# The last output tile of an attention, soft-MoE and MLP chain: own staging buffer, tile-by-tile last steps, two store queues

### What does this kernel compute?

```python
def _moe2_ref(x, w_in, w_out):          # x: 2304 x 512, w_in: 512 x 2048, w_out: 2048 x 512
    h = x @ w_in
    g = np.where(h >= 1, h, np.where(h <= -1, 0.0, (h + 1) ** 2 / 4))
    return (g @ w_out).astype(np.float32)
# x = moe(attention(pool(q), k, v)); moe ends in c @ slot_out, and the kernel
# folds slot_out @ w_in into w_stack, so that h = c_stack.T @ w_stack
```

### What does the change do?

The last output tile (n = 17) gets a buffer `o_last` at the address of `g_hi0`, which the last group doesn't use. In the last group, steps 14 and 15 are done for tile 0, then for tile 1, then for tile 2, and no longer step by step over all tiles. SyncE's queue sends the first half of the last tile, ScalarE's queue the second.

```diff
@@ -141,6 +141,7 @@
     o_stage = [at(f"o_stage{i}", [P, DM], 61952 + 4 * DM * i) for i in range(2)]
     wo_raw = at("wo_raw", [P, NF, DM], 66048)
     wo_lo = at("wo_lo", [P, NF, DM], 66048, F32R)
+    o_last = at("o_last", [P, DM], 98816)
     g_hi = [at(f"g_hi{i}", [P, NF, GW], 98816 + (2 * i) * NF * GW * 4, F32R) for i in range(2)]
     g_lo = [at(f"g_lo{i}", [P, NF, GW], 98816 + (2 * i + 1) * NF * GW * 4, F32R) for i in range(2)]
 
@@ -247,6 +248,14 @@
             eng.wait_ge(piece_loaded[place_of(p)], 16 if p < PLACES else 32)
 
         HALF_BLOCK = BANK // 2
+
+        rows = out.rearrange("(b s) d -> b s d", b=B)
+
+        def out_rows(n, h):
+            b, g = (2 * n + h) // NT, (2 * n + h) % NT
+            if g < 8:
+                return rows[b, 0:4 * P, :].rearrange("(p t) d -> p t d", t=4)[64 * (g % 2):64 * (g % 2) + 64, g // 2, :]
+            return rows[b, 4 * P:SQ, :]
 
         def ht_bank(half):
             return 6 if half == 0 else 0
@@ -424,18 +433,12 @@
                 load_w_out(i)
 
 
-            rows = out.rearrange("(b s) d -> b s d", b=B)
-            for n in range(TT):
+            for n in range(TT - 1):
                 sp.wait_ge(out_drained, n + 2)
                 for h in range(2):
-                    blk = 2 * n + h
-                    b, g = blk // NT, blk % NT
-                    src = o_stage[n % 2][64 * h:64 * h + 64, :]
-                    if g < 8:
-                        dst = rows[b, 0:4 * P, :].rearrange("(p t) d -> p t d", t=4)[64 * (g % 2):64 * (g % 2) + 64, g // 2, :]
-                    else:
-                        dst = rows[b, 4 * P:SQ, :]
-                    sp.dma_start(dst, src).then_inc(stored[n % 2], 16)
+                    sp.dma_start(out_rows(n, h), o_stage[n % 2][64 * h:64 * h + 64, :]).then_inc(stored[n % 2], 16)
+            sp.wait_ge(out_drained, TT + 1)
+            sp.dma_start(out_rows(TT - 1, 0), o_last[0:64, :]).then_inc(stored[(TT - 1) % 2], 16)
             sp.wait_ge(stored[0], 32 * (TT // 2))
             sp.wait_ge(stored[1], 32 * (TT // 2))
 
@@ -935,14 +938,29 @@
                     if f == NF - 1:
                         mm.then_inc(o_full, 1)
 
-            def group(grp, par, last=False):
+            def group(grp, par):
 
                 for f in range(NF):
                     if f + LEAD < NF:
                         hidden(grp, f + LEAD)
-                    elif not last:
+                    else:
                         hidden(grp + 1, f + LEAD - NF)
                     project(grp, par, f)
+
+            def last_group(grp, par):
+
+                for f in range(NF - 2):
+                    if f + LEAD < NF:
+                        hidden(grp, f + LEAD)
+                    project(grp, par, f)
+                pe.wait_ge(g_split, NF * grp + NF)
+                for t in range(3):
+                    o, toks = ps[:, 2 + 3 * par + t, :], slice(P * t, P * t + P)
+                    for f in (NF - 2, NF - 1):
+                        pe.matmul(o, g_hi[par][:, f, toks], wo_hi[:, f, :], start=False, stop=False)
+                        pe.matmul(o, g_lo[par][:, f, toks], wo_hi[:, f, :], start=False, stop=False)
+                        mm = pe.matmul(o, g_hi[par][:, f, toks], wo_lo[:, f, :], start=False, stop=(f == NF - 1))
+                    mm.then_inc(o_full, 1)
 
             def first_group():
                 for f in range(1, NF):
@@ -980,7 +998,7 @@
             with pe.Fori(0, NG // 2 - 1) as i:
                 group(2 * i + 1, 1)
                 group(2 * i + 2, 0)
-            group(NG - 1, 1, last=True)
+            last_group(NG - 1, 1)
 
 
         @block.scalar
@@ -1212,8 +1230,12 @@
             with act.Fori(1, NG // 2) as i:
                 group(2 * i, 0)
                 group(2 * i + 1, 1)
-            for n in range(3 * (NG - 1), 3 * NG):
+            for n in range(3 * (NG - 1), TT - 1):
                 copy_out(n, n % 2, 2 + n % 6)
+            act.wait_ge(o_full, TT)
+            nc.scalar.activation(o_last[:, :], ps[:, 2 + (TT - 1) % 6, :], ACT.Copy).then_inc(out_drained, 1)
+            act.wait_ge(out_drained, TT + 1)
+            nc.scalar.dma_start(out_rows(TT - 1, 1), o_last[64:P, :]).then_inc(stored[(TT - 1) % 2], 16)
 
 
         @block.vector
```

### Where does the old version spend its time?

One profiled execution on the slowest core, in us unless ns is written; L12 is line 12 of the kernel. 1 busy time (PEld: TensorE's weight loads), 2 busy tenths in 40 slices (PEclk: granted clock), 3 DMA queues, 4 the chain that ended last, 5 costly groups with the idle time before them and its releaser, 6 DMA issues.

```text
span 754.8 us, 16897 instructions
## 1 busy us (share of the span) xinstructions
PE 730.2 (97%) x6404; PEld 545.3 (72%) x6404; DVE 480.5 (64%) x764; ACT 395.4 (52%) x784; POOL 477.2 (63%) x399
## 2 busy tenths in 40 slices
PE   4999999999999999999999999999999999999996
PEld 2777777776777777777777776533778888888885
DVE  7677676776776776767768746523895455454541
ACT  1566565664665655646656543313755454545452
POOL 1578878788788787887887873211784444444442
PEclk9999999999999999999999999999999999999999
DMA  3233334424425334344343208899401010101011
GB/s 101 67 91 80 104 104 135 121 90 135 118 89 149 106 105 147 93 137 117 99 133 113 79 26 311 314 388 367 162 1 43 0 43 0 42 0 42 1 42 43
DMA packets 51621, 81.82 MB, mean 108 GB/s; under 512 B 14556, under 2 KB 20572, under 8 KB 51548
## 3 DMA queue, kind: packets, MB, share of 16 engines
q1 hardware_dynamic: 51548, 80.83, 34.8%
HBM read 75.94 MB, written 4.79 MB: 107 GB/s over the span
## 4 chain that ended last, share of the span: by engine, by line
PE 86%; POOL 5%; DVE 4%; issue 2%; ACT 1%; DMA 1%; SPq 0%; POOLq 0%; DVEq 0%; ACTq 0%
PE ps L644 17%; PE ps L621 8%; PE ps L934 8%; PE ps L933 8%; PE ps L932 8%; PE ps L589 6%; PE ps L623 5%; PE ps L625 5%; PE ps L627 5%; POOL p_sum L483 4%; PE ps L655 3%; PE ps L554 2%; PE ps L820 2%; PE ps L922 2%; PE ps L846 2%
## 5 line engine op out<-in xcount | busy, mean ns | idle before, releaser
L483 POOL TENSOR_TENSOR p_sum<-p_sum,probs 128x576 f32<-128x576 f32 x158 | 234.7, 1485 | 23.2 <-ACT probs L1003 0.9
L1268 DVE TENSOR_REDUCE mx<-ps 128x2 f32<-128x1024 f32 (+1 forms) x160 | 189.4, 1218 | 81.7 <-PE ps L589 79.7
L1003 ACT ACTIVATE probs<-ps 128x576 f32<-128x576 f32 x288 | 183.8, 652 | 39.9 <-PE ps L627 26.0
L522 POOL TENSOR_TENSOR g_lo<-g_buf,g_hi 128x384 fp32r<-128x384 f32 x96 | 102.1, 1066 | 99.1 <-ACT g_hi L1164 99.1
L644 PE MATMUL ps<-probs,v_sb 128*64 128x288 f32 x1152 | 146.8, 409 | 0.1
L644 PEld LDWEIGHTS ps<-probs,v_sb 128*64 128x64 f32 x1152 | 79.9, 137 | 56.1 <-issue 5.2
L1497 DVE SCALAR_TENSOR_TENSOR v_buf<-u_buf 128x384 f32<-128x384 f32 x96 | 60.8, 634 | 87.3 <-ACT u_buf L1157 86.3
L932 PE MATMUL ps<-wo_hi,g_hi 128*128 128x512 f32 x288 | 112.9, 392 | 1.1 <-POOL g_lo L522 1.1
L934 PE MATMUL ps<-wo_lo,g_hi 128*128 128x512 f32 x288 | 113.1, 393 | 0.0
L933 PE MATMUL ps<-wo_hi,g_lo 128*128 128x512 f32 x288 | 112.9, 392 | 0.0
L1157 ACT ACTIVATE u_buf<-ps,half 128x384 f32<-128x384 f32 x96 | 55.6, 580 | 93.5 <-PE ps L922 93.5
(11 more groups left out here) (204 smaller groups left out, 1087.8 us busy)
## 6 DMA issues: line engine op xcount, KB each, us to landing
pre<-in_moe_w SPq DMA_DIRECT2D x41, 512.0 KB, 4.7
k_raw<-in_k SPq DMA_DIRECT2D x32, 288.0 KB, 3.9
v_sb<-in_v SPq DMA_DIRECT2D x32, 288.0 KB, 3.4
q_raw<-in_q SPq DMA_DIRECT2D x32, 256.0 KB, 2.6
from_x<-in_moe_w SPq DMA_DIRECT2D x9, 512.0 KB, 5.4
out<-o_stage SPq DMA_DIRECT2D x36, 128.0 KB, 2.3
p_inv<-inv_dram SPq DMA_DIRECT2D x62, 72.0 KB, 2.6
staged<-in_moe_w SPq DMA_DIRECT2D x8, 512.0 KB, 8.3
```

Source lines behind the costliest of these rows:

```text
L483: nc.gpsimd.tensor_tensor(total, total, probs[:, u, :], ALU.add).then_inc(probs_added, 1)
L1003: nc.scalar.activation(dst, ps[:, b0:b0 + 2, 0:HALF], ACT.Exp, scale=SCORE_SCALE).then_inc(exp_done, 1)
L1268: top = nc.vector.tensor_reduce(mx[0:w, NC * t:NC * t + 2], ps[0:w, b:b + 2, :], AX.X, ALU.max)
```

### What were the times without the change?

| what | value |
| --- | --- |
| median of 3 runs | 756.68 us (756.43 to 756.69) |
| the profiled execution's own time | 756.79 us |
| its span in the trace | 754.8 us |
| PE busy | 730.2 us, 97% |
| DVE busy | 480.5 us, 64% |
| ACT busy | 395.4 us, 52% |
| POOL busy | 477.2 us, 63% |
| granted TensorE clock, mean | 0.997 |
| DMA queue `hardware_dynamic` | 80.83 MB, 34.8% of 16 engines |

### What did the forecast say?

TensorE was to bound the kernel up to the last matmul, then a tail of transfers. Buffer wait 2.23 plus parallel issue 0.5, less 0.1 taken back: 756.68 - 2.6 = 754.1 us, range 753.4 to 755.1 in 8 cases of 10.

### What happened to the run time?

Change in run time: -0.44%.

The changed kernel takes 752.9 us (median of 5 runs, 752.29 to 753.83) against 756.48 us for the kernel before (5 runs). The ratio is 0.9956 with a 95% interval of 0.9944 to 0.9967: faster by 2.5 to 4.2 us. Forecast were 754.1 us and a range down to 753.4.

The account below looks back on a forecast made before the run.

Parts of the forecast that it names:

- the chain of the tail: Behind the last matmul: copy, issue and landing of the last tile's store set the end; 2.7 us off, 0.1 taken back.
- The wait for the staging buffer: Last tile's copy out of PSUM: with its own buffer it starts at 748.30 instead of 750.53, 2.23 us earlier.
- The reordering: Steps 14 and 15: tiles 0 and 1 move forward, SyncE's queue is just free for the last tile, TensorE doesn't stall.
- The parallel issue: Last tile's store: its second half no longer stands behind an issue of 0.47 to 0.60 us, about 0.5 us more off.
- The failed step: Last tile's store: 0.1 us taken back for closer packets and a first transfer from ScalarE's queue, whose duration no row gave.

### Why the prediction had the chain of the tail right and the time too high

**The main cause.** The change is faster because the tail, from the start of the last matmul over the last tile's copy, the issue and the landing of its store to the end of the span, is 2.65 us shorter: 6.93 us before, 4.26 and 4.31 us in two profiles after. That is most of the 3.2 us between the mean times (756.35 us over 40 runs before, 753.11 us over 10 after).

**The wait for the staging buffer: right in the trace, but not worth its size alone.** The prediction took 2.23 us off, since the last tile's copy waited 2.32 us for an older store. That start did move from 2.66 to 0.43 us behind the last matmul. Yet with the own buffer alone the time fell by only 0.80 us (ratio 0.9990), because SyncE's queue was still issuing tiles 0 and 1: the copy ended at 748.32 and its store was issued at 749.42. The tail was 1.02 us shorter (5.91 us), and the time outside the span (an execution's time less its span) 0.18 us longer (2.13 us against 1.95). The prediction said that without the reordering the queue would not be free; the size of it is now known.

**The reordering: right.** It was said to free the queue in time and to cost TensorE nothing. With the order alone the time fell by 1.56 us (ratio 0.9981), the most that either the order or the buffer gives alone. They overlap: the two together, with one queue, gave 756.34 - 754.27 = 2.07 us of median, less than 0.80 + 1.56. In the changed kernel TensorE had its last operand at 743.09 and came to the tile-by-tile part at 743.59, without a wait. SyncE's queue was free 0.2 us ahead of the last copy's end; the prediction had 0.1.

**The parallel issue: right in the tail's sum, not in its parts.** The prediction took 0.5 us off because the second half no longer stands behind an issue, and gave 0.1 us back. With both halves from SyncE's queue the tail was 4.70 us, with two queues 4.26 and 4.31: 0.4 us, as the two terms together say. But ScalarE's half landed 2.6 us after its issue where SyncE's take 2.3, so 0.3 us had to be given back: the last landing lies 3.9 us behind the last matmul's start with one queue and 3.65 with two. The other 0.2 us came between that landing and the end of the span, 0.8 us with one queue and 0.6 with two, for which the sum had no term. That the tail came out as forecast (2.6 against 2.65) is in part luck. The Trainium skill, DMA: Bandwidth & Descriptors, section "Issuing engines are not separate DMA queues", says that issuing from several engines only saves the time on the sequencer. The trace agrees for the tail: 0.4 us saved, against an issue of 0.47 to 0.60 us. For the whole it does not: the second queue saved 0.9 us, more than one issue, and the measurement decides.

**The failed step: what a transfer from ScalarE's queue costs.** The prediction knew it only as a cost, part of the 0.1 us that it gave back, and put what follows the last landing at nothing. The runs showed a gain behind the 0.3 us of the slower landing. Every kernel that sent part of the last tile from ScalarE's queue spent 1.63 to 1.82 us outside the span, in 26 runs; every kernel that used SyncE's queue alone spent 1.86 to 2.18 us, in 68 runs. With both halves on ScalarE's queue, issued one behind the other, it was still 1.79 us. So the second queue took off 0.44 us there against the same kernel with one queue (2.13 - 1.69), and the change as a whole 0.26 us against the kernel before, as the own buffer goes with 0.2 us more. The second queue's whole worth is 0.9 us of mean time (754.03 - 753.11) where the prediction had 0.5 - 0.1 = 0.4.

**What the miss of 1.2 us adds up from.** The forecast was 754.1 us, measured were 752.9. The forecast started from 756.68 us, the median of three runs; over five the kernel before had 756.48: 0.2 us. The tail gave 2.67 us in the first pair of profiles where 2.6 was forecast: 0.07. Outside the span it was 0.25 us in that pair. The remaining 0.68 us, over half, is in neither; by subtraction it lies ahead of the last matmul, whose start the prediction kept at 747.87 us: it was 747.44 in the first profile of the changed kernel. So the failed step explains 0.25 us of the miss in time, and the cause of the largest part stays open.

**The rest is not settled.** 2.65 and 0.25 us leave 0.68 us of the 3.58 us between the first medians, and 0.3 us of the 3.2 us over all runs. It lies ahead of the last matmul, where the edits change nothing. Repeating the changed kernel moved its median from 752.90 to 753.44 us and its profiled last matmul from 747.44 to 747.89 us, while the kernel before has it at 747.87. Single spans of one kernel scatter by about 1.5 us. So most of it may be chance, which these few runs do not show; a small effect on the earlier stages is not ruled out. One visible part is a granted TensorE clock that fell in the profile of before and not in the one of after. The stretches of before, 480 to 490 us (TensorE's busy time in us follows the stretch's length; the third column from the end is the granted clock, then the share of the DMA engines and GB/s):

```profile
480.00:485.00 5.00, 4.09 (x33) 2.03 (x31) 4.77 (x14) 0.79 (x3) 2.35 (x2) 1.00 0.66 205
485.00:490.00 5.00, 4.62 (x32) 1.48 (x35) 0.43 (x3) 0.00 (x0) 0.63 (x1) 0.68 1.05 397
```

and the same stretches of the changed kernel:

```profile
480.00:485.00 5.00, 4.14 (x31) 2.05 (x30) 4.70 (x14) 1.53 (x4) 3.00 (x3) 1.00 0.63 201
485.00:490.00 5.00, 4.57 (x44) 2.10 (x48) 1.13 (x6) 0.00 (x0) 0.63 (x1) 1.00 1.06 399
```

A mean of 0.68 is a stretch partly at 1.2 GHz instead of 2.4, right behind one in which TensorE was busy for only 4.09 of 5 us. That gap alone did not bring the fall about: with 4.14 us busy the changed kernel kept its clock, and with 4.09 us so did four of the other kernels tried. The fall cost about 0.32 x 5 = 1.6 us there, but only 0.43 us of lead was left at the last matmul: the changed kernel had been 0.7 us behind ahead of the fall (the `s_all` matmuls start at 484.3 in one and 485.0 in the other), and 0.5 us of the cost was made good later. Of the eight profiles one other has the fall, that of the kernel with the new order alone, whose last matmul started at 748.04; in the six without it that was at 747.09 to 747.89:

```profile
485.00:490.00 5.00, 4.62 (x29) 1.56 (x32) 0.59 (x3) 0.00 (x0) 0.63 (x1) 0.66 1.05 398
```

Whether the fall belongs to a kernel or to chance stays open. It would take 1.6 / 755 = 0.002 off a run's mean clock. That was 0.999 or 1.000 in nine of the ten runs of the changed kernel, so these had no such fall. In the 40 runs of before it was 0.996 to 0.998, but there the longer tail takes something off as well, since the clock is also low behind TensorE's last matmul, as in this stretch of before:

```profile
753.00:754.00 1.00, 0.00 (x0) 0.00 (x0) 0.00 (x0) 0.00 (x0) 0.00 (x0) 0.53 0.49 113
```

**The range.** It reached down 0.7 us from the forecast, to 753.4; the first median, 752.90 us, lies below it and the repeated one, 753.44, just inside. That is narrower than the scatter of one kernel's runs, and it had nothing for what lies outside the chain that was summed.

### What carries over to other kernels?

Write the tail of a kernel as a chain (last matmul, copy, issue, landing) and ask at each link for the second-latest resource: the own staging buffer alone shortened the tail by 1.0 us and not 2.2, because the issuing queue, with 0.6 us per store, became the next limit. Finishing the last tiles one after another instead of all at once cost TensorE nothing and freed buffer and queue together. When a few microseconds are at stake, forecast the chain, but give the range the scatter of the whole kernel, and look at what follows the last landing, and at the time outside the span, as parts of their own.

### What did the runs show of the hardware that was not expected?

- The time of an execution less its span went with the queue that sends the last data: 1.63 to 1.82 us where ScalarE's queue sent some of it, 1.86 to 2.18 us where SyncE's alone did. Among the latter it went with the last tile's buffer too: 2.07 to 2.18 us with its own, 1.86 to 2.01 with the two staging buffers. What happens in that time no trace shows; why it differs stays open.
- From the start of the last issue to the end of the span, the kernels that use SyncE's queue alone need the same time: 754.8 - 751.7 = 3.1 us before, 753.2 - 750.1 = 3.1 with the own buffer, 752.0 - 748.9 = 3.1 with one queue. With both halves from ScalarE's queue it was 751.8 - 749.0 = 2.8 us. The landing itself is no faster there, 2.4 us against 2.3; what is shorter is the time from the last landing to the end of the span, 0.4 us instead of 0.8.
- A first and only transfer from ScalarE's queue landed in 2.6 us, 0.3 us more than one from SyncE's queue issued at the same moment; with the old matmul order, where it was issued alone at 748.14, it was 2.6 us as well. Two engines issued at once without delaying each other's issue (0.47 and 0.57 us).
